# Order of pieces at a new block, order of loads for the fifth duo, and the state transposed in row halves

**Trace summary.** How to read it: one execution, slowest core, us unless ns; L and a number is a source line. 1 busy time by engine, 2 the same in 40 slices (tenths; PEclk the granted TensorE clock), 3 DMA queues, 4 the chain that set the end, 5 groups by cost and what they waited for, 6 DMA issues and landing times.

```text
span 1529.9 us, 37351 instructions
## 1 busy us (share of the span) xinstructions
PE 1393.9 (91%) x16320; PEld 1199.3 (78%) x16320; DVE 778.5 (51%) x1137; ACT 486.7 (32%) x861; POOL 410.0 (27%) x787
## 2 busy tenths in 40 slices
PE   3177769999899989999989999999999999999999
PEld 2177657777777777777767899899899999899898
DVE  7836637677576686654566533333333333333333
ACT  1032334544445454455555312121111212121111
POOL 0516248446455474560020201010010101010000
PEclk9997689989989999999999999999999999999999
DMA  5544653945736657453454301001010101000012
GB/s 143 133 92 115 152 116 92 205 105 150 174 105 179 137 137 185 98 150 78 135 161 123 100 32 38 1 1 38 1 39 0 39 1 38 1 1 1 1 48 56
DMA packets 169349, 130.04 MB, mean 85 GB/s; under 512 B 118884, under 2 KB 141924, under 8 KB 168164
## 3 DMA queue, kind: packets, MB, share of 16 engines
q1 hardware_dynamic: 137380, 92.93, 24.5%
q10 hardware_dynamic: 31808, 34.74, 8.5%
HBM read 107.19 MB, written 20.45 MB: 83 GB/s over the span
## 4 chain that ended last, share of the span: by engine, by line
PE 69%; DVE 12%; DMA 6%; issue 4%; POOL 4%; ACT 2%; SPq 2%; DVEq 0%; ACTq 0%; POOLq 0%
PE bank L750 30%; PE bank L758 21%; PE bank L790 5%; DVE CI L856 2%; POOL LU L1294 2%; POOL PROD L1292 2%; PE bank L794 2%; PE bank L582 1%; DVE KBT L867 1%; DMA LN<-blocks_scratch 1%; DVE CT L847 1%; PE bank L722 1%; PE bank L569 1%; DMA XZ<-turned_scratch 1%; PE bank L687 1%
## 5 line engine op out<-in xcount | busy, mean ns | idle before, releaser
L758 PE MATMUL bank<-UC,HH 128*128 128x320 f32 x1536 | 345.6, 309 | 0.2 <-DVE X L1040 0.2
L1248 ACT ACTIVATE HH<-bank 128x512 fp32r<-128x512 f32 x192 | 114.4, 598 | 524.7 <-PE bank L750 524.7
L750 PE MATMUL bank<-XC_hi,UC 128*128 128x512 f32 x768 | 270.4, 392 | 0.9 <-DVE HL L1065 0.9
L1065 DVE SCALAR_TENSOR_TENSOR HL<-bank,HH 128x512 fp32r<-128x512 f32 x192 | 132.1, 691 | 253.9 <-ACT HH L1248 253.8
L758 PEld LDWEIGHTS bank<-UC,HH 128*128 128x128 f32 x1536 | 258.6, 188 | 2.6 <-DVE X L1040 0.7
L758 PE MATMUL bank<-UC,HL 128*128 128x320 f32 x768 | 236.9, 308 | 0.0
L1312 POOL TENSOR_TENSOR UC<-RAWC,UC 128x352 fp32r<-128x352 f32 x64 | 62.6, 1015 | 637.0 <-ACT UC L1216 637.0
L1044 DVE SCALAR_TENSOR_TENSOR X<-bank,P,X 128x320 f32<-128x320 f32 x168 | 92.5, 551 | 171.5 <-PE bank L758 171.5
L750 PEld LDWEIGHTS bank<-XC_hi,UC 128*128 128x128 f32 x768 | 144.1, 188 | 32.2 <-DVE HL L1065 1.1
L1294 POOL TENSOR_TENSOR LU<-LU,PROD 128x30 f32<-128x30 f32 (+4 forms) x330 | 160.2, 486 | 25.9
L1292 POOL TENSOR_TENSOR PROD<-LN,LU 128x30 f32<-128x30 f32 (+4 forms) x330 | 155.2, 470 | 25.9
(11 more groups left out here) (112 smaller groups left out, 2594.9 us busy)
## 6 DMA issues: line engine op xcount, KB each, us to landing
U1R<-in_wb ACTq DMA_DIRECT2D x46, 384.0 KB, 3.5
U2R<-in_wb ACTq DMA_DIRECT2D x46, 320.0 KB, 3.6
RAWC<-in_wc SPq DMA_DIRECT2D x8, 1408.0 KB, 6.4
KBT<-in_kb SPq DMA_DIRECT2D x24, 416.0 KB
RV<-in_rv SPq DMA_DIRECT2D x12, 832.0 KB
VU<-in_vn SPq DMA_DIRECT2D x12, 640.0 KB
LN<-blocks_scratch SPq DMA_DIRECT2D x24, 256.0 KB, 5.8
CT<-in_w SPq DMA_DIRECT2D x24, 211.2 KB
```

The lines of the kernel that those rows point to most:

```text
L750: t = pe.matmul(bank[i][:, :], lhs, rhs, start=n == 0, stop=n == len(pairs) - 1)
L758: t = pe.matmul(bank[i][:, 0:DM], g[:, f, cols], wt, start=f == 0 and n == 0, stop=f == n_f - 1 and n == 2)
L1065: dve.scalar_tensor_tensor(out=HL[step % 2][:, f, :], in0=bank[i][:, :], scalar=0.0, in1=HH[step % 2][:, f, :].bitcast(F32), op0=ALU.max, ...
L1248: act.activation(HH[step % 2][:, f, :], bank[i][:, :], ACT.Relu).then_inc(hh_c, 1)
```

**Starting point.**

- time, median of 3 runs: 1530.18 us (1527.09 to 1531.66)
- the profiled execution: 1531.71 us, its span 1529.9 us
- TensorE matmuls busy: 1393.9 us, 91% of the span
- VectorE / ScalarE / GpSimd busy: 51% / 32% / 27%
- chain that ended last: TensorE 69%, VectorE 12%, DMA 6%, GpSimd 4%

**Reference program.**

```python
for t in range(S):
    kt, vt, rt = (k[:, :, t], v[:, :, t], r[:, :, t])
    wt, at, bt = (w[:, :, t], a[:, :, t], b[:, :, t])
    y[:, :, t] = np.einsum('bhd,bhde->bhe', rt, state)
    Sa = np.einsum('bhde,bhe->bhd', state, at)
    state_decay = state * wt[:, :, None, :] - np.einsum('bhd,bhe->bhde', Sa, bt)
    state = state_decay + np.einsum('bhd,bhe->bhde', vt, kt)
...
h = x @ w_in;  r = np.maximum(h, 0.0);  g = r * r;  x = g @ w_out
...
p = domain_probs / (domain_probs.sum(-1, keepdims=True) + 1e-09)
for e in range(E):
    h = np.maximum(x @ w1[e], 0.0)
    out += p[:, e:e + 1] * (h @ w2[e])
```

**Modification.** At a new block, which begins at an odd place of the row of pieces, the up piece and the down piece change places, and the up piece takes the matmuls with XB_lo behind those with XB_hi, with a wait of its own. The decays of the fifth duo are loaded after `store_y(1, 1)` and its keys after `lanes(3)`; both were loaded between `save_blocks(3)` and `lanes(3)`. The state is transposed by matmuls that contract 40 rows in each half, into two banks, instead of 104 rows into one.

```diff
             def fill():
...
-                if n < 2 or n < N_PIECES - 2 and n % 2 == 0:
+                begins = 2 < n < N_PIECES - 2 and (n // 2 + 1) % (2 * UNITS) == 0
+                is_up = n < 2 or n < N_PIECES - 2 and n % 2 == (1 if begins else 0)
+                if is_up:
                     at = n if n < 2 else n // 2 + 1
                     up(at)
                     square(at)
                 else:
-                    down((n - 3) // 2 if n < N_PIECES - 2 else n - N_PIECES // 2)
+                    down((n // 2 * 2 - 2) // 2 if n < N_PIECES - 2 else n - N_PIECES // 2)
+                if n % 2 and n > 1 or n >= N_PIECES - 2:
                     g, f = divmod((n + 1) // 2, 2)
...
                 store_y(1, 1)
+                for x in range(2):
+                    load_decays(4, x)
                 scale(3, 1)
...
                 save_blocks(3)
+                lanes(3)
                 for x in range(2):
-                    load_decays(4, x)
                     load_keys(4, x)
-                lanes(3)
                 own(3)
...
-                i = take(banks_a)
+                i1, i2 = take(banks_a), take(banks_a)
                 pe.wait_ge(state_new, k + 1)
                 for to, x, q in HEADS:
-                    for par, lo in enumerate((0, C)):
-                        t = pe.matmul(bank[i][lo:lo + D, to * D:(to + 1) * D], st[:, x, q, :],
-                                      ident[0:ROWS, lo:lo + D], start=True, stop=True)
-                t.then_inc(st_turned, 1)
-                banks_a.free[i] = sd_ready, 2 * k + 2
+                    cols = slice(to * D, (to + 1) * D)
+                    even = pe.matmul(bank[i1][0:D, cols], st[0:D, x, q, :], ident[0:D, 0:D], start=True, stop=True)
+                    odd = pe.matmul(bank[i2][C:ROWS, cols], st[C:ROWS, x, q, :], ident[C:ROWS, C:ROWS], start=True,
+                                    stop=True)
+                even.then_inc(st_turned, 1)
+                odd.then_inc(st_turned, 1)
+                banks_a.free[i1] = sd_ready, 2 * k + 1
+                banks_a.free[i2] = sd_ready, 2 * k + 2
...
+                if rest:
+                    pairs = tuple(pairs[n] for n in (0, 2, 3, 5, 1, 4, 6, 7))
                 for n, (lhs, rhs) in enumerate(pairs):
+                    if rest and n == 4:
+                        pe.wait_ge(xb_lo, rest)
                     t = pe.matmul(bank[i][:, :], lhs, rhs, start=n == 0, stop=n == len(pairs) - 1)
...
+                begins = f == 0 and g % UNITS == 0
                 if f == 0:
                     pe.wait_ge(up_lo, g + 1)
-                    if g % UNITS == 0:
-                        pe.wait_ge(xb_lo, blk + 1)
+                if begins:
+                    pe.wait_ge(xb_hi, blk + 1)
```

More of the change, by code:

```diff
@@ L731, in output, with up_bank @@
                 banks_a.free[i] = y_ready, k + 1
-                i = take(banks_a)
+                i1, i2 = take(banks_a), take(banks_a)
                 pe.wait_ge(state_new, k + 1)
                 for to, x, q in HEADS:
-                    for par, lo in enumerate((0, C)):
-                        t = pe.matmul(bank[i][lo:lo + D, to * D:(to + 1) * D], st[:, x, q, :],
-                                      ident[0:ROWS, lo:lo + D], start=True, stop=True)
-                t.then_inc(st_turned, 1)
-                banks_a.free[i] = sd_ready, 2 * k + 2
-            def up_bank(i, u, uf, f, hi, lo, tail, cols):
+                    cols = slice(to * D, (to + 1) * D)
[6 more added lines that the diff above has]
+                banks_a.free[i2] = sd_ready, 2 * k + 2
+            def up_bank(i, u, uf, f, hi, lo, tail, cols, rest=None):
                 def rows(part, piece):
@@ L765, in up @@
                 i = take(banks_u)
+                begins = f == 0 and g % UNITS == 0
                 if f == 0:
                     pe.wait_ge(up_lo, g + 1)
-                    if g % UNITS == 0:
-                        pe.wait_ge(xb_lo, blk + 1)
+                if begins:
+                    pe.wait_ge(xb_hi, blk + 1)
                 up_bank(i, U1B[g % 2], UB_F, f, XB_hi[blk % 2], XB_lo[blk % 2], XB_tail[blk % 2],
-                        slice(0, BT)).then_inc(up_b, 1)
+                        slice(0, BT), blk + 1 if begins else None).then_inc(up_b, 1)
                 banks_u.free[i] = gf_b, at + 1
@@ L899, in update @@
                 if c:
-                    dve.wait_ge(st_turned, k)
+                    dve.wait_ge(st_turned, 2 * k)
                 elif j >= 2:
-                    dve.wait_ge(st_turned, k - 2)
+                    dve.wait_ge(st_turned, 2 * (k - 2))
                 dve.tensor_tensor(st[:, :, :, :], TS[:, :, :, :],
@@ L925, in output @@
                                   CT[j % 3][:, :, :, c, 0:C], ALU.mult).then_inc(y_ready, 1)
+                banks_a.take()
                 banks_a.take()
@@ L1147, in output @@
                 banks_a.take()
-                i = banks_a.take()
-                act.wait_ge(st_turned, k + 1)
+                i1, i2 = banks_a.take(), banks_a.take()
+                act.wait_ge(st_turned, 2 * k + 2)
                 act.wait_ge(y_done, k + 1)
@@ L1152, in output @@
                     act.wait_ge(states_zero, 4)
-                for par, lo in enumerate((0, C)):
+                for par, (i, lo) in enumerate(((i1, 0), (i2, C))):
                     act.activation(SD[j % 2][lo:lo + D, :, par * D:(par + 1) * D],
```

**Forecast.** Behind about 230 us TensorE was taken to bound the kernel. Gains of 5 us (LN's load), 5 us (new block) and 1.5 us (transposition) summed to 11.5 us, giving 1518.5 us, between 1511 and 1526.

**Outcome.** The kernel now needs 0.86% more time.

| | before | after |
|---|---|---|
| median | 1530.36 us (4 runs) | 1542.52 us (4 runs, 1539.7 to 1547.4) |
| ratio | | 1.0086, interval 1.0055 to 1.0117 |
| span of the profiled execution | 1529.9 us | 1539.4 us |

A forecast was written before the change was run, and what follows sets the result against it.

The forecast's parts named there:

- The step that failed: At a new block, a down piece and four matmuls by high parts fill TensorE's XB_lo waits of 11.6 us; 5 us gained.
- the two up pieces that share one bank: After the new block's exchange, RL and GF must empty the bank between them, put at about 1 us each time.
- The load of LN: Start of the fourth duo's chain to XZ: LN's load starts GpSimd earlier, 5 of 6.4 us gained, reaching the end.
- the loads that still follow closely: Keys and the next duo's values behind LN share the DMA engines, so only 5 of the 6.4 us were counted.
- The transposition in row halves: State transposition, 21.2 us before: the new 40 by 40 pair lies near the old 55 ns; 1.5 us gained.
- the third bank: The bank that the transposition's output now takes in addition; counted as costing nothing.
- The way to end slower: Pairs cost 78 ns (plus 8.8 us), up pieces eat the block's gain, decays slow third duo's XZ: 1539 us; slower 0.05.

**Why the prediction was wrong.**

The forecast was 1518.5 us, 11.5 us faster; the change made the kernel 12.2 us slower (1542.52 against 1530.36 us, ratio 1.0086, interval 1.0055 to 1.0117).

**The main cause** is that at a new block of 512 tokens the down piece, a piece of work for TensorE, was put directly behind the splitting of its own weights. VectorE makes the low parts of those weights (U2B) after XB_lo and a scan, so TensorE, which before waited for XB_lo (11.6 us at five blocks), now waits for something that comes still later: 26.5 us of waits for U2B between 240 and 800 us, against 5.0 before. With only the splitting moved one piece earlier in the changed kernel these waits fell to 9.4 us, and the time fell from 12.2 us over the kernel before to 1.2 us under it (1525.71 against 1526.93 us). With the order of pieces changed alone in the kernel before it took 1546.43 us against 1526.93.

**The step that failed** said that a down piece and the four matmuls by XB_hi fill the time in which TensorE waited for XB_lo, so that the waits vanish; it was counted as a gain of 5 us. The waits for XB_lo did vanish, but the step took the down piece to be ready whenever TensorE came to it, and never looked at what it waits for and where that stands in VectorE's queue. The clock is not what it missed: at the fifth block the piece behind a 2.33 us wait took 3.4 us at a granted clock of 0.54, where the piece at that place took 2.0 us at 1.00 before, but from the seventh of the 24 chunks to the last the mean granted clock was 0.97 in both kernels. The order of pieces cost 19.5 us by itself. Even with the weights split in time no gain from it shows: that kernel holds the moved loads too, and ended at 1525.71 us where moving the loads alone gave 1520.84 (their intervals against the kernel before, 0.9965 to 1.0019 and 0.9936 to 0.999, overlap). TensorE waited in it 1.4 to 1.9 us at each of four blocks between the two up pieces that share one bank, where the forecast had about 1 us, and still 9.4 us for U2B. Of the two halves of the new order, putting XB_lo's matmuls last was harmless: alone it gave 1523.74 us against 1526.67.

**The load of LN** was forecast to gain 5 of 6.4 us, kept to the end. That held: with the loads moved alone the kernel took 1520.84 us against 1526.93, 6.1 us less. LN (the blocks that GpSimd inverts) took 4.26 us in the kernel after against 11.24 before, so the loads that still follow closely, which were to keep 1.4 us of the gain, kept none of it. XZ, the inverted blocks that TensorE waits for, landed 6.3 us earlier. A part of that is luck of the one trace of the kernel before, in which XZ landed at 225.8 us; in three other kernels with the old order of loads it landed at 220.1 to 222.5, and in four with the new order at 215.6 to 219.5.

**The transposition in row halves** was forecast to gain 1.5 us. Its busy time went from 21.2 to 20.0 us, so the pair came out at 52 ns (20.0 us for 384 pairs), near the old 55. In the time nothing showed: 1527.88 us against 1526.93 with this part alone, ratio 0.9984 to 1.0036. So the 1.5 us are not shown, and the third bank cost nothing that could be measured.

**The way to end slower** that was named, pairs at 78 ns and decays that slow the third duo's XZ, did not come about: the pair took 52 ns, and the third duo's XZ took 3.12 us against 3.41 before. The kernel became slower by another way.

**What stays open.** Between the seventh chunk and the last the changed kernel lost 16.3 us by its trace. TensorE's busy time there was 467.6 us before and 468.7 us after, and its idle time grew by 15.2 us. The waits for U2B account for 19.4 of these (21.9 against 2.5), less the 11.2 for XB_lo that went away. Longer waits for the keys and for the bank of the up pieces come to 4.3 (6.7 and 2.4 against 4.5 and 0.3), and 3.1 more lie in gaps for which the profile shows no releaser (8.6 against 5.5). Which of these last two follow from the long waits for U2B was not separated by a run. Why the parts measured alone add up to 14.4 us (19.5, less 6.1, and 1.0) and the whole to 12.2 is within the intervals and was not followed.

**What to carry to other kernels.**

When two pieces of work change places because one of them waits, ask what the other waits for, and where that stands in the queue of the engine that makes it: on an engine that takes its work in order, a thing asked for directly behind its making is no filler. Here a wait of 2.0 us for XB_lo became one of 5.8 us for U2B at the third block. What makes the operand has to move ahead together with the piece that uses it. A load that starts the chain of another engine should not stand behind loads that nobody waits for yet. Here LN's 512 KB stood behind six loads of 1.7 MB together, and issuing those at other places was worth 6 us.

**What the runs showed of the hardware.**

LN comes in two transfers of 256 KB. The second took 11.24 us, with the DMA engines 97% busy, where six other loads had been issued right ahead of it, and 4.17 to 4.61 us in the four kernels where those were moved away, at a DMA share of 0.73 in the kernel after. There 2.3 MB of other loads were still issued right behind it.

Contracting 40 rows in each half into two banks is hardly faster than 104 rows into one: 52 ns for a pair against 55 ns for two records before. These are busy times, which hold the end of the last record of each burst. In TensorE's rows by line of the kernel after, from 0 to 770 us, the pair is:

```profile
L742 PE MATMUL bank<-CONST,ST 40*40 40x40 f32 x384 | 20.0, 208 | 0.0
L741 PE MATMUL bank<-CONST,ST 40*40 40x40 f32 x384 | 19.9, 208 | 0.4 <-issue 0.4
```

The starts stand closer together. The first and the last of the 32 records of one burst of the pair, and of the 64 records of one burst of products of 40 rows by 64 columns that are spread over all four quarters of the array, both at the full clock:

```profile
757.79 0.23 PE L741 MATMUL bank<-CONST,ST 40*40 40x40 f32 x1
...
758.40 0.20 PE L742 MATMUL bank<-CONST,ST 40*40 40x40 f32 x1
```

```profile
752.25 0.27 PE L704 MATMUL bank<-RV 40*64 40x64 f32 x1
...
753.19 0.22 PE L710 MATMUL bank<-RV,ZT 40*64 40x64 f32 x1
```

The pair's records start 20 ns apart (0.61 us over 31 distances), those in four quarters 15 ns apart (0.94 us over 63). The Trainium skill, TensorE: Matmul & The Clock Gate, section "Wait — 56ns, not 53.3ns?", gives about 25 ns as the least distance between the starts of two matmuls. Counted by record neither agrees with it, and there the measurement decides. Counted by whole float32 product, of two records each, the distances are 39 and 30 ns, above that figure.
